# K stored by chunks with the memory keys between them, and four input buffers

## The edit

K was stored once per chunk, 64 columns each (56 keys and the 8 memory keys), 256 columns per head pair. It is now stored in the order of the tokens, 32 keys and 8 memory keys in turn, with 24 keys at the end: 184 columns per head pair. The 64 columns that a chunk reads start 40 columns apart and overlap those of the next chunk. V keeps its size, and its rows take the same order of keys. There are four input buffers in place of three; GpSimd fills the fourth with zeros.

```diff
-NBUF = 3
+NBUF = 4
...
-K_COLS = PAIRS * CPT * KEYS
+K_STEP = CHUNK + MEM
+K_ROW = K_STEP * CPT + HALO
+K_COLS = PAIRS * K_ROW
...
+QK_COLS = 2 * K_COLS + Q_COLS
...
-        lower = Area(W_plain, 0, 2 * PART)
-        qk_in = [lower.take(2 * K_PITCH) for j in range(NBUF)]
-        v_win = [lower.take(2, V_COLS) for j in range(NBUF)]
+        in_cols = QK_COLS + 2 * V_COLS
+        assert NBUF * in_cols <= RANK
+        qk_in = [W_plain[:, in_cols * j:in_cols * j + QK_COLS] for j in range(NBUF)]
+        keys_in = [W_plain[:, in_cols * j:in_cols * j + 2 * K_PITCH].rearrange("p (h c) -> p h c", h=2) for j in range(NBUF)]
+        v_win = [W_plain[:, in_cols * j + QK_COLS:in_cols * (j + 1)].rearrange("p (h c) -> p h c", h=2) for j in range(NBUF)]
...
         def k_of(g, r, c):
-            at = KEYS * (CPT * r + c)
-            return qk_in[g % NBUF].rearrange("p (h c) -> p h c", h=2)[:, :, at:at + KEYS]
+
+            at = K_ROW * r + K_STEP * c
+            return keys_in[g % NBUF][:, :, at:at + KEYS]
...
+            for side in key_sides(3):
+                nc.gpsimd.memset(side, 0.0).then_inc(keys_zero[3], 1)
+            for h in range(2):
+                nc.gpsimd.memset(v_win[3][:, h, :], 0.0).then_inc(values_zero[3], 1)
             index(preference, [[0, TPB], [-1, E]], base=E)
...
-                    nc.vector.memset(scores[j2][P - CHUNK:P, :, WIN - RIGHT:WIN], MASKED).then_inc(masked, 1)
+                    nc.vector.memset(scores[j2][P - CHUNK:P, :, KEYS - RIGHT:KEYS], MASKED).then_inc(masked, 1)
```

More of the change, by code:

```diff
@@ L1300, in _laid_out @@
     q_t = q.reshape(BATCH, PAIRS, 2, TPB, P, HD).transpose(0, 3, 2, 5, 1, 4).reshape(N_TILES, 2, HD, Q_COLS)
-    k_w = np.stack([np.concatenate([k_pad[:, :, CHUNK * n:CHUNK * n + WIN], mem_k], axis=2) for n in range(n_chunks)], axis=2)
-    k_w = k_w.reshape(BATCH, PAIRS, 2, TPB, CPT, KEYS, HD).transpose(0, 3, 2, 6, 1, 4, 5).reshape(N_TILES, 2, HD, K_COLS)
+    k_w = []
+    for t in range(TPB):
+        at = [P * t + CHUNK * c for c in range(CPT + 1)]
+        k_w.append(np.concatenate([x for n in at[:CPT] for x in (k_pad[:, :, n:n + CHUNK], mem_k)] + [k_pad[:, :, at[CPT]:at[CPT] + HALO]], axis=2))
+    k_w = np.stack(k_w, axis=2).reshape(BATCH, PAIRS, 2, TPB, K_ROW, HD).transpose(0, 3, 2, 5, 1, 4).reshape(N_TILES, 2, HD, K_COLS)
     qk = np.stack([np.concatenate([k_w[:, 0], q_t[:, 0]], axis=2), np.concatenate([q_t[:, 1], k_w[:, 1]], axis=2)], axis=1)
-    v_w = np.stack([np.concatenate([v_pad[:, :, CHUNK * n:CHUNK * n + WIN], mem_v], axis=2) for n in range(n_chunks)], axis=2)
+    v_w = np.stack([np.concatenate([v_pad[:, :, CHUNK * n:CHUNK * n + CHUNK], mem_v, v_pad[:, :, CHUNK * n + CHUNK:CHUNK * n + WIN]], axis=2) for n in range(n_chunks)], axis=2)
     v_w = np.pad(v_w, ((0, 0), (0, 0), (0, 0), (0, 0), (0, 1)), constant_values=1.0)
```

## The computation

```python
# attention: 4 batches, 8 heads, 768 tokens, 64 columns per head; chunks of 32 queries
for c in range(nc):
    l_start = max(0, c * 32 - 16)
    r_end = min(S, c * 32 + 32 + 8)
    k_full = concat([mem_k, k[l_start:r_end]])      # 8 memory keys + up to 56 keys
    v_full = concat([mem_v, v[l_start:r_end]])
    a = softmax(scale * q_c @ k_full.T)
    out[c * 32:c * 32 + 32] = a @ v_full
x = out as (3072 tokens, 512)
# mixture of 8 experts, one per token (argmax of the gate)
x[mask_e] = gate_w * (relu(x[mask_e] @ w1[e]) @ w2[e])
# last block
y = elu(x @ w_in) @ w_out
```

## Where the time went without the edit

| what | before |
|---|---|
| median of 3 runs | 1060.23 us (1059.72 to 1061.53) |
| profiled execution, own time | 1058.07 us |
| its span | 1056.3 us |
| TensorE matmul busy | 988.2 us (94%) |
| VectorE busy | 466.1 us (44%) |
| ScalarE busy | 259.3 us (25%) |
| GpSimd busy | 175.5 us (17%) |
| read from HBM | 66.08 MB |
| mean granted TensorE clock | 0.978 |

### One profiled run, no edit

One profiled execution on the slowest core, in us unless ns is written; L12 is line 12 of the kernel. 1 busy time (PEld: TensorE's weight loads), 2 busy tenths in 40 slices (PEclk: granted clock), 3 DMA queues, 4 the chain that ended last, 5 costly groups with the idle time before them and its releaser, 6 DMA issues.

```text
span 1056.3 us, 16496 instructions
## 1 busy us (share of the span) xinstructions
PE 988.2 (94%) x5904; PEld 809.6 (77%) x5905; DVE 466.1 (44%) x844; ACT 259.3 (25%) x405; POOL 175.5 (17%) x122
## 2 busy tenths in 40 slices
PE   5988677999999999996899999999999999999995
PEld 4877555788888888885688888888888888888884
DVE  5765564422222322224754545454454545445442
ACT  2433331222222222222122223222222222222220
POOL 3022225600064640003700100010010001001001
PEclk9999878999999999999999999999999999999998
DMA  7999837411143341111201101010110101001001
GB/s 258 334 339 322 295 102 218 163 49 40 40 129 120 98 141 40 42 68 52 88 1 40 40 1 41 1 40 1 41 40 0 40 0 40 0 0 40 1 1 40
DMA packets 29773, 88.26 MB, mean 84 GB/s; under 512 B 4512, under 2 KB 4512, under 8 KB 29728
## 3 DMA queue, kind: packets, MB, share of 16 engines
q1 hardware_dynamic: 16432, 49.27, 14.0%
q0 software_dynamic: 8736, 31.49, 8.7%
q10 hardware_dynamic: 4560, 6.88, 1.7%
HBM read 66.08 MB, written 21.54 MB: 83 GB/s over the span
## 4 chain that ended last, share of the span: by engine, by line
PE 83%; DMA 6%; DVE 5%; SPq 2%; issue 2%; ACT 2%; POOL 1%; ACTq 0%; DVEq 0%; POOLq 0%
PE duo L759 8%; PE duo L760 8%; PE duo L761 8%; PE duo L639 4%; PE duo L640 4%; PE duo L641 4%; PE solo L655 4%; PE solo L657 4%; PE solo L656 4%; PE solo L767 4%; PE duo L769 4%; PE duo L767 4%; PE duo L768 4%; PE solo L769 4%; PE solo L768 4%; DMA W_plain<-in_qk 3%
## 5 line engine op out<-in xcount | busy, mean ns | idle before, releaser
L759 PE MATMUL duo<-mem_r,W 128*128 128x512 f32 x384 | 154.4, 402 | 6.3 <-DVE mem L1258 6.3
L760 PE MATMUL duo<-mem_r,W 128*128 128x512 f32 x384 | 152.3, 397 | 0.0
L761 PE MATMUL duo<-mem_r,W 128*128 128x512 f32 x384 | 151.6, 395 | 0.0
L928 ACT ACTIVATE mem<-mem 128x512 f32<-128x512 f32 x96 | 60.7, 632 | 292.6 <-DVE mem L1253 292.6
L1253 DVE TENSOR_SCALAR mem<-duo 128x512 f32<-128x512 f32 x96 | 66.4, 691 | 132.2 <-PE duo L761 131.5
L510 POOL DMA_INDIRECT out<-staging,mem x24 | 23.4, 974 | 503.6 <-DVE staging L1244 499.0
L1260 DVE TENSOR_TENSOR mem_r<-mem,mem_r 128x512 fp32r<-128x512 f32 x96 | 69.0, 719 | 66.9 <-ACT mem_r L930 66.9
L639 PE MATMUL duo<-W,mem_r 128*128 (+1 forms) x208 | 86.9, 418 | 5.9 <-DVE mem_r L1092 3.5
L930 ACT ACTIVATE mem_r<-mem 128x512 fp32r<-128x512 f32 x96 | 60.6, 632 | 127.9 <-DVE mem L1258 127.9
L759 PEld LDWEIGHTS duo<-mem_r,W 128*128 128x128 f32 x384 | 72.7, 189 | 24.1 <-issue 7.9
L842 ACT ACTIVATE mem<-duo 128x512 f32<-128x512 f32 x52 | 31.1, 598 | 234.2 <-PE duo L641 234.2
(11 more groups left out here) (185 smaller groups left out, 1559.9 us busy)
## 6 DMA issues: line engine op xcount, KB each, us to landing
W_plain<-in_qk SPq DMA_DIRECT2D x48, 384.0 KB, 5.5
W_plain<-in_v SPq DMA_DIRECT2D x48, 260.0 KB, 4.9
staging<-in_moe_w POOLq DMA_DIRECT2D x8, 1024.0 KB, 6.9
mem<-xs SPq DMA_DIRECT2D x27, 257.0 KB, 2.7
ys<-mem ACTq DMA_DIRECT2D x26, 256.5 KB, 3.7
mem<-ys SPq DMA_DIRECT2D x6, 1026.0 KB, 5.4
staging<-in_moe_w_in POOLq DMA_DIRECT2D x4, 1024.0 KB, 6.5
staging<-in_moe_w_out POOLq DMA_DIRECT2D x4, 1024.0 KB, 6.3
```

The costliest lines, as they stand in the source:

```text
L759: nc.tensor.matmul(psA[f % 2], w_in_at(0, kk, f), gxh[j][:, kk, :], start=(kk == 0), stop=False)
L760: nc.tensor.matmul(psA[f % 2], w_in_at(0, kk, f), gxl[j][:, kk, :], start=False, stop=False)
L761: done = nc.tensor.matmul(psA[f % 2], w_in_at(1, kk, f), gxh[j][:, kk, :], start=False, stop=(kk == KD - 1))
```

## Measured

Change in run time: -1.2%.

| | before | after |
|---|---|---|
| median | 1060.88 us (1059.72 to 1062.48, 4 runs) | 1048.61 us (1046.92 to 1050.78, 4 runs) |
| span of the profiled execution | 1056.3 us | 1045.2 us |
| mean granted TensorE clock | 0.978 | 0.978 |
| read from HBM | 66.08 MB | 62.54 MB |
| first scatter instruction of batch 2 | 111.22 us | 100.68 us |

The change makes the kernel 12.3 us faster, ratio 0.9884, 95% interval 0.9861 to 0.9908. The profiled pair differs by 11.1 us, and all of that is there when the second product of the last block begins (503.0 to 491.9) and stays to its end (1042.8 to 1031.7). Of it, 10.5 us are there at 100 us, when the scatter of batch 2 begins. So the attention stage has nearly all of the gain.

What follows compares the result with a forecast made beforehand. Attention was taken as bound closely by DMA engines (96% busy, 336 GB/s) and TensorE (3.73 us a tile). Counting 10 of 12.1 us held plus about 0.5 at the start, 1060.2 - 10.5 = 1049.7 us, range 1046.5 to 1055.5.

Steps and rivals of the forecast that it cites:

- TensorE is held for 12.1 us between tiles 3 and 21: Attention stage: tiles 3 to 21 take 82.9 us, unheld 70.8; of the 12.1 us between, 10 counted as gain.
- The DMA engines limit the stage, 96% busy at 336 GB/s: Attention stage, 50 to 80 us: 3.5 MB less over 24 tiles saves 10.5 us of transfer time at 336 GB/s.
- A tile's loads must be smaller for the queue to get ahead between the scatters: Attention loads: smaller loads need 3.5 us a tile, below TensorE's 3.73, so the queue can get ahead between scatters.
- The fourth buffer gives K three tiles' time where it had two: Attention loads: a batch's scatter, about 4.7 us, exceeds the slack; the longer landing time should ride over most of it.
- About 0.5 us at the start: Start of the kernel: smaller first loads and shorter fills of zeros give about 0.5 us more.
- The extra fills on GpSimd cost nothing: GpSimd: the extra fills come before its index tables, which VectorE needs much later; effect nothing.
- The lower clock that could take it back: Long TensorE-bound stages: 1.3% over 900 us would take back 12 us, ending near 1062 us; slower given 0.02.
- the 70.8 us of an unheld TensorE: Attention stage, tiles 3 to 21: 18 steps of 3.73 us plus 3 x 0.68 and 3 x 0.53 us.

## Review

### Why the prediction was right, and where it was not

The main cause of the gain is that the loads of K and Q are issued earlier against the tile that needs them. It is shown by a kernel that keeps three buffers and every byte and only issues K and Q ahead of V: it took 1048.65 us, 11.0 us below the kernel before, where the whole change gave 12.3 us and, in a second set of runs, 10.2 us. Four buffers without the smaller K took 1049.90 us, 10.6 us below. The smaller K with three buffers took 1057.13 us, 3.4 us below. Each is taken against the kernel before of the same set of runs.

- *The time, 1049.7 us, range 1046.5 to 1055.5.* Measured 1048.61 us.
- *TensorE is held for 12.1 us between tiles 3 and 21, 7.7 us of it waits, the rest slow running after them; 10 us can be had.* Right. The stretch became 10.3 us shorter. That slow running is the clock: in the kernel with the smaller K alone, a wait of 2.47 us was followed by about 9 us at the lower level of 1.2 GHz, and cost 7.1 us in two steps. The Trainium skill, "TensorE: Matmul & The Clock Gate", section "HAM oscillation — how this bites in real kernels", describes such a fall of the clock at gaps in which TensorE waits for DMA; this trace agrees in kind, with scores of 1.94 us in place of 1.05 us behind the wait.
- *The DMA engines limit the stage, 96% busy at 336 GB/s; 147 KB fewer per tile, at that rate, are 10.5 us.* This is the step that failed. 336 GB/s was not the rate that the engines could give. With the same bytes they moved 377 GB/s with a fourth buffer and 373 GB/s with K ahead of V, both at 0.99 busy. At 373 GB/s a tile's old 1.32 MB take 3.5 us, already below the 3.73 us that TensorE needs for a tile. With its scatter a batch of six old tiles is 9.5 MB: 25 us at 373 GB/s and 23 us at the 410 GB/s reached from 62 to 75 us, against 23.6 us of a TensorE that nothing holds. So the margin is thin, and that the old size is enough is shown by the waits: none for K and Q over 0.6 us was left. The smaller K came out 3.4 us below by itself, of which its profile has only 0.4 us between tiles 3 and 21, and gave nothing that these runs resolve beside the fourth buffer. The forecast time did not suffer, as it was counted from the held time (10 of 12.1 us, and 0.5 us at the start); that the bytes at 336 GB/s also give 10.5 us is a coincidence.
- *A tile's loads must be smaller for the queue to get ahead between the scatters.* Not needed, for the same reason: it got ahead with the old size.
- *The fourth buffer gives K three tiles' time where it had two, which rides over the scatters.* Right, and it is most of the gain, not only a help beside the smaller loads: 10.6 us with the fourth buffer alone. Loads issued during the scatters took 8.5 and 10.3 us to land; two tiles' time less the issue of V is about 6.3 us, three tiles' time is 3.7 us more.
- *About 0.5 us at the start.* Not to be judged. Tile 3's outputs began 0.25 us earlier in the first profile, 28.41 in place of 28.66, but at 26.39 to 28.57 us in the four others, also where nothing at the start had been made shorter (26.56 with four buffers alone). It goes with the speed of TensorE there: where the third scores matmul took 1.08 or 1.26 us, tile 3 began at 26.56 or 26.39 us; where it took 1.96 us, at 28.37 to 28.66 us.
- *The extra fills on GpSimd cost nothing.* Nothing speaks against it: with them TensorE began the first scores at 7.74 us, before at 8.32 us.
- *The lower clock that could take it back.* It did not come: 0.978 before and after. Between the first and the last start of one matmul of the last block's second product both profiles take 539.8 us.

A high busy share of the DMA engines is weak evidence of a full stream. The Trainium skill says so in "Perfetto Trace Analysis", section "Identifying the Most-Contended Engine", where the rate is to be used in place of the occupancy. This case agrees: 0.96 busy went with 336 GB/s and 0.99 with 377, and in the kernel after 0.92 went with 308 GB/s from 20 to 50 us, while TensorE was busy 29.36 of 30 us. The Trainium skill, "DMA: Bandwidth & Descriptors", section "Specifications", has about 358 GB/s as a core's share of HBM and 435 GB/s as the ceiling of the fabric. Here one core alone moved 377 GB/s over 30 us and 410 GB/s from 62 to 75 us, so the second was the one to measure the 336 against.

### What to carry to other kernels

Before counting what a smaller transfer saves, compare the time between the issue of a load and its first use with its landing time at the worst moment, here during the scatters: if the load lands late although the engines can move more, issue it earlier. The issue order of one queue can cost as much as a missing buffer, since a load waits behind every load before it and all that those wait for. Look for the highest rate in the same trace before calling any rate the limit: in the trace of the kernel before, cut from 20 to 110 us into 40 slices of 2.25 us, the highest is 427 GB/s.

### What was not expected of the hardware

The DMA engines gave more when the loads were issued earlier, though they were busy nearly all the time in either case. With the same bytes per tile, the stretch from 62 to 75 us, in which no scatter was issued, moved 368 GB/s before and 410 GB/s with K issued ahead of V:

```profile
62.00:75.00 13.00, 10.94 (x220) 9.70 (x212) 5.80 (x14) 3.83 (x7) 0.00 (x0) 0.87 0.99 368
```

```profile
62.00:75.00 13.00, 12.50 (x259) 11.17 (x251) 9.11 (x26) 4.74 (x10) 0.00 (x0) 1.00 1.02 410
```

The first is the kernel before, the second K ahead of V; the busy shares are 0.99 and 1.02. It is not only the mix of transfers: in this stretch a packet of K and Q, 6144 bytes, took 258 ns in the mean before and 238 ns with K ahead of V, one of V, 4160 bytes, 176 and 163 ns. That more transfers under way at once make the rate may be the reason; no run here tried it.

TensorE also met short waits of a new kind once it no longer waited for K, such as this one of the kernel after, the scores split in two:

```profile
84.32 0.39 PE L546 MATMUL duo<-W_plain 128*32 128x128 f32 x5
85.59 1.06 PE L546 MATMUL duo<-W_plain 128*32 128x128 f32 x27 [0.88 <-issue]
```

From 20 to 112 us the kernel before and the smaller K alone have none that the timeline shows. After has two (1.3 us), its second profile five (2.7 us), K ahead of V four (2.5 us), four buffers alone five (3.5 us). They are most of what keeps tiles 3 to 21 above the 70.8 us of an unheld TensorE. The one shown comes behind the fifth of the 32 matmuls of tile 19's scores in all four profiles (0.88 to 1.16 us), so it goes with a place in the program. What they wait for, the profile doesn't show, and no run here tried it.
